# A retention, token-mixing and gating chain on one core: x made token-major by block transposes and transfers instead of on TensorE

## The edit

x is no longer transposed on TensorE. VectorE transposes it in blocks of 32x32 into `xt`, four transfers store the blocks' rows to a tensor in HBM, and one transfer loads them back as xn. Within a row the features then stand in another order, (group, tile, feature) instead of (tile, group, feature): the columns of w_theta are reordered on the host in the same way, and the ring's split reads and writes zr and zi through permuted views. The rounding of theta moves from VectorE to ScalarE (`store_whole`), and VectorE subtracts the constant and theta in one operation, which turns the fraction's sign; the sine's scale is negated for it. The bank that the transposes used serves as a second bank for theta. The identity leaves the table of constants.

```diff
--- before.py
+++ after.py
...
@@ -102,13 +103,12 @@
         gate = tok2.take("gate", [P, 2, HALF])
 
         small = Region(at_small, nc.sbuf_usable_end if isinstance(nc.sbuf_usable_end, int) else 229344)
-        TABLES = P + H + CHUNKS * H + (CHUNKS - 1) * PAIRS
+        TABLES = H + CHUNKS * H + (CHUNKS - 1) * PAIRS
         consts = small.take("consts", [P, TABLES])
-        ends = list(itertools.accumulate((P, H, CHUNKS * H, (CHUNKS - 1) * PAIRS)))
-        ident = consts[:, 0:ends[0]]
-        kdec = consts[:, ends[0]:ends[1]]
-        ksdec = consts[:, ends[1]:ends[2]].rearrange("p (c h) -> p c h", c=CHUNKS)
-        sdec = consts[:, ends[2]:ends[3]].rearrange("p (c m) -> p c m", c=CHUNKS - 1)
+        ends = list(itertools.accumulate((H, CHUNKS * H, (CHUNKS - 1) * PAIRS)))
+        kdec = consts[:, 0:ends[0]]
+        ksdec = consts[:, ends[0]:ends[1]].rearrange("p (c h) -> p c h", c=CHUNKS)
+        sdec = consts[:, ends[1]:ends[2]].rearrange("p (c m) -> p c m", c=CHUNKS - 1)
         gcol = small.take("gcol", [P, DT])
         bias = small.take("bias", [P, S])
         stats = small.take("stats", [P, NCH, 6])
@@ -135,6 +135,7 @@
         xh = a2.take("xh", [P, 2, D], F32R)
         xl = a2.take("xl", [P, 2, D], F32R)
         xn = a2.take("xn", [P, 2, D])
+        xt = a2.take("xt", [P, 2, GROUPS_OF_32, D // GROUPS_OF_32])
         frac = a2.take("frac", [P, 2, D])
         whole = a2.take("whole", [P, D])
         size = a2.take("size", [P, D])
@@ -144,7 +145,7 @@
         psum = [ctx.enter_context(nc.psum_tensor(f"bank{n}", [P, 2, BANK], F32)) for n in range(0, 8, 2)]
         banks = [psum[n // 2][:, n % 2, :] for n in range(8)]
         bank_scores, bank_y = banks[0:2], banks[4:6]
-        bank_state, bank_xn, bank_theta = banks[2], banks[6], banks[7]
+        bank_state, bank_theta = banks[2], banks[6:8]
         y = psum[2][:, :, 0:D // 2].rearrange("p r (a t) -> p a r t", t=P)
 
         sems = {}
...
@@ -287,6 +289,15 @@
             p = next(p for p in phases if p.name == name and p.b == b)
             return p.full0 + p.n_banks
 
+        def by_feature(r):
+
+            src = ring_tiles[r][0]
+            return src.rearrange("p (a m f) -> p m a f", m=DT, f=32) if r < 2 * B * CHUNKS else src
+
+        def ring_part(r, part):
+            part = ring[:, r % RING, part, 0:ring_tiles[r][0].shape[1]]
+            return part.rearrange("p (m a f) -> p m a f", m=DT, f=32) if r < 2 * B * CHUNKS else part
+
         evac_sem = {"act": act_evac, "dve": dve_evac}
 
 
@@ -326,6 +337,21 @@
                 src = theta_tiles[n][0] if n < DT else weights[n - DT][1]
                 sp.dma_start(stage[:, slot, 0:src.shape[1]], src).then_inc(stage_in[slot], 16)
 
+            def store_rows(i):
+
+                sp.wait_ge(xt_ready, i + 1)
+                for a in range(GROUPS_OF_32):
+                    sp.dma_start(rows_out[i].rearrange("(b t) (a f) -> a t b f", t=32, a=GROUPS_OF_32)[a],
+                                 xt[a * 32:(a + 1) * 32, i % 2, :, :]).then_inc(rows_stored[i % 2], 16)
+
+            def load_rows(i):
+
+                sp.wait_ge(rows_stored[i % 2], 16 * GROUPS_OF_32 * (i // 2 + 1))
+                if i >= 2:
+                    sp.wait_ge(zr_ready, i - 1)
+                    sp.wait_ge(zi_ready, i - 1)
+                sp.dma_start(xn[:, i % 2, :], rows_out[i]).then_inc(xn_arrived[i % 2], 16)
+
             load_scores(0)
             load_values(0)
             sp.dma_start(qdec[:, :, :], q_decay).then_inc(qdec_in, 16)
@@ -336,14 +362,19 @@
                 load_weight(n)
             load_values(2)
             for i in range(IN_SLOTS, NCH):
+                store_rows(i - 3)
                 load_scores(i)
                 load_values(i)
+                load_rows(i - 3)
                 if i == 4:
                     for n in range(DT, DT + PRE):
                         load_weight(n)
                 if i == 6:
                     sp.dma_start(gcol[:, :], g_ln).then_inc(late_in, 16)
                     sp.dma_start(bias[:, :], b_sg).then_inc(late_in, 16)
+            for i in range(NCH - 3, NCH):
+                store_rows(i)
+                load_rows(i)
             for n in range(DT + PRE, DT + len(weights)):
                 load_weight(n)
             for p in phases:
@@ -411,27 +442,18 @@
                                        start=(c == 0 and a == 0), stop=(a == 1), skip_group_check=True)
                 mm.then_inc(y_done, 1)
 
-            def x_rows(i):
-
-                pe.wait_ge(x_stored, i + 1)
-                if i == 0:
-                    pe.wait_ge(consts_in, 16)
-                if i >= 1:
-                    pe.wait_ge(xn_stored, i)
-                for m in range(DT):
-                    mm = pe.transpose(bank_xn[:, m * P:(m + 1) * P], x[:, m, i * P:(i + 1) * P], ident)
-                mm.then_inc(xn_done, 1)
-
             def theta(i):
                 pe.wait_ge(xl_ready, i + 1)
-                if i >= 1:
-                    pe.wait_ge(frac_ready, i)
+                if i == 0:
+                    pe.wait_ge(pe_warm, 1)
+                if i >= 2:
+                    pe.wait_ge(frac_ready, i - 1)
                 for m in range(DT):
                     if i == 0:
                         pe.wait_ge(wtheta_ready, m + 1)
                     hi, lo = xh[:, i % 2, m * P:(m + 1) * P], xl[:, i % 2, m * P:(m + 1) * P]
                     for n, (a, w) in enumerate(((hi, wtheta_hi), (hi, wtheta_lo), (lo, wtheta_hi))):
-                        mm = pe.matmul(bank_theta[:, :], a, w[:, m, :], start=(m == 0 and n == 0),
+                        mm = pe.matmul(bank_theta[i % 2][:, :], a, w[:, m, :], start=(m == 0 and n == 0),
                                        stop=(m == DT - 1 and n == 2))
                 mm.then_inc(theta_done, 1)
 
@@ -476,10 +498,8 @@
                         pe.wait_ge(state_ready, B * (CHUNKS - 1))
                     elif n in (4, 5):
                         pe.wait_ge(x_stored, NCH)
-                    elif n == 6:
-                        pe.wait_ge(xn_stored, NCH)
-                    elif n == 7:
-                        pe.wait_ge(frac_ready, NCH)
+                    elif n >= 6:
+                        pe.wait_ge(frac_ready, NCH - 7 + n)
 
                 if only is not None:
                     wait_tile(only)
...
@@ -520,16 +540,13 @@
                 if i != 2 and i % CHUNKS < CHUNKS - 1:
                     delta(i)
                 if i >= 2:
-                    x_rows(i - 2)
                     theta(i - 2)
                 if i == 2:
                     delta(i)
                 outputs(i)
 
             wide(phases[0], only=0)
-            x_rows(NCH - 2)
             theta(NCH - 2)
-            x_rows(NCH - 1)
             wide(phases[0], only=1)
             theta(NCH - 1)
             wide(phases[0], begun=2)
@@ -560,18 +577,18 @@
                 act.activation(xh[:, i % 2, :].rearrange("p (m t) -> p m t", m=DT), x[:, :, i * P:(i + 1) * P],
                                ACT.Copy).then_inc(xh_ready, 1)
 
-            def store_xn(i):
-                act.wait_ge(xn_done, i + 1)
-                if i >= 2:
-                    act.wait_ge(zr_ready, i - 1)
-                    act.wait_ge(zi_ready, i - 1)
-                act.activation(xn[:, i % 2, :], bank_xn[:, :], ACT.Copy).then_inc(xn_stored, 1)
+            def store_whole(i):
+
+                act.wait_ge(theta_done, i + 1)
+                if i >= 1:
+                    act.wait_ge(frac_ready, i)
+                act.activation(whole[:, :], bank_theta[i % 2][:, :], ACT.Copy, bias=ROUND).then_inc(whole_ready, 1)
 
             def sine(i):
                 act.wait_ge(frac_ready, i + 1)
                 if i >= 2:
                     act.wait_ge(zi_ready, i - 1)
-                act.activation(sin[:, i % 2, :], frac[:, i % 2, :], ACT.Sin, scale=TWO_PI).then_inc(sin_ready, 1)
+                act.activation(sin[:, i % 2, :], frac[:, i % 2, :], ACT.Sin, scale=-TWO_PI).then_inc(sin_ready, 1)
                 if i >= 1:
                     act.wait_ge(cos_ready, i)
                 act.activation(size[:, :], frac[:, i % 2, :], ACT.Abs).then_inc(size_ready, 1)
@@ -587,12 +604,13 @@
             def split(r):
 
                 src, (ready, count) = ring_tiles[r]
+                src = by_feature(r)
                 if EARLY <= r < RING:
                     act.wait_ge(y_done, NCH)
                 elif r >= RING:
                     act.wait_ge(*used(r - RING))
                 act.wait_ge(ready, count)
-                act.activation(ring[:, r % RING, 0, 0:src.shape[1]], src, ACT.Copy).then_inc(split_hi, 1)
+                act.activation(ring_part(r, 0), src, ACT.Copy).then_inc(split_hi, 1)
 
             def split_weight(n):
 
@@ -621,7 +639,7 @@
                     sine(i - 3)
                     cosine(i - 3)
                 if i >= 2:
-                    store_xn(i - 2)
+                    store_whole(i - 2)
```

(42 more changed lines are left out.)

## The computation

```python
def _attn_ref(q, k, v):                    # q, k, v: [2, 8, 768, 64]
    for t in range(S):
        state = gamma * state + outer(k[:, :, t], v[:, :, t])
        y[:, :, t] = scale * q[:, :, t] @ state

def _moe_ref(x, w_theta, w_tok_r, w_tok_i, w_ch):   # x: [2, 768, 512]
    theta = x @ w_theta
    zr, zi = x * cos(theta), x * sin(theta)
    u = x + einsum('ts,bsd->btd', w_tok_r, zr) + einsum('ts,bsd->btd', w_tok_i, zi)
    return u + maximum(u @ w_ch, 0)

def _moe2_ref(x, w_in, g_ln, w_sg, b_sg, w_out):
    u, v = split(gelu_tanh(x @ w_in))
    v_s = einsum('ts,bsd->btd', w_sg, layer_norm(v) * g_ln) + b_sg
    return x + (u * v_s) @ w_out
```

## The kernel as it stood

| | before |
|---|---|
| time, median of 3 | 374.57 us (374.5 to 374.84) |
| the profiled execution: time, span | 374.47 us, 372.7 us |
| TensorE matmul busy | 365.6 us (98%), x2488 |
| VectorE busy | 184.3 us (49%) |
| ScalarE busy | 118.6 us (32%) |
| GpSimd busy | 96.8 us (26%) |
| moved by DMA | 29.20 MB, mean 78 GB/s |
| mean granted TensorE clock | 1.00 of full speed |
| chain that ended last | TensorE 91%, GpSimd 3%, VectorE 2% |

### Profiler output for the unedited kernel

One profiled execution on the slowest core, in us unless ns is written; L12 is line 12 of the kernel. 1 busy time (PEld: TensorE's weight loads), 2 busy tenths in 40 slices (PEclk: granted clock), 3 DMA queues, 4 the chain that ended last, 5 costly groups with the idle time before them and its releaser, 6 DMA issues.

```text
span 372.7 us, 5947 instructions
## 1 busy us (share of the span) xinstructions
PE 365.6 (98%) x2488; PEld 342.1 (92%) x2488; DVE 184.3 (49%) x277; ACT 118.6 (32%) x189; POOL 96.8 (26%) x70
## 2 busy tenths in 40 slices
PE   7999999999899999999999999999999999999996
PEld 5788787889799999999999998998899999999996
DVE  3977776775792261122445451531451148266514
ACT  1455463547542111111042421463327111102100
POOL 2243854226895000000051610147015000000000
PEclk9999999999999999999999999999999999999999
DMA  8977466201444000000011410015000000000404
GB/s 275 391 294 245 136 196 198 117 2 43 133 129 135 1 3 0 0 2 0 2 59 57 127 42 2 0 32 167 0 2 0 0 2 0 2 0 3 146 23 171
DMA packets 15291, 29.20 MB, mean 78 GB/s; under 512 B 1824, under 2 KB 4000, under 8 KB 15264
## 3 DMA queue, kind: packets, MB, share of 16 engines
q1 hardware_dynamic: 15120, 28.71, 23.1%
q10 hardware_dynamic: 144, 0.10, 0.1%
HBM read 25.67 MB, written 3.15 MB: 77 GB/s over the span
## 4 chain that ended last, share of the span: by engine, by line
PE 91%; POOL 3%; DVE 2%; issue 1%; DMA 1%; ACT 1%; ACTq 0%; POOLq 0%
PE bank L460 73%; PE bank L434 8%; PE bank L409 3%; PE bank L371 3%; PE bank L403 2%; PE bank L422 2%; PE bank L386 2%; POOL wtok L824 1%; DMA consts<-in_tables 1%; POOL zr L818 1%; DVE wtheta_lo L675 1%; POOL ks L811 1%; DVE ring L719 1%; POOL cmask L837 0%; ACT cos L585 0%
## 5 line engine op out<-in xcount | busy, mean ns | idle before, releaser
L460 PE MATMUL bank<-wtok,ring 128*128 128x384 f32 x576 | 101.4, 335 | 1.6 <-DVE ring L719 1.5
L460 PEld LDWEIGHTS bank<-wtok,ring 128*128 128x128 f32 x576 | 99.8, 188 | 2.7 <-DVE ring L719 2.4
L460 PE MATMUL bank<-wsg_hi,ring 128*128 128x384 f32 x192 | 48.9, 334 | 0.0
L460 PEld LDWEIGHTS bank<-wsg_hi,ring 128*128 128x128 f32 x192 | 34.7, 188 | 0.0
L824 POOL TENSOR_TENSOR win_lo<-stage,win_hi 128x512 fp32r<-128x512 f32 x8 | 13.2, 1659 | 83.0 <-ACT win_hi L612 83.0
L719 DVE TENSOR_TENSOR ring<-x,ring 128x768 fp32r<-128x768 f32 x16 | 17.4, 1091 | 32.4 <-ACT ring L595 32.4
L460 PE MATMUL bank<-ring,wch_hi 128*128 128x384 f32 x128 | 32.5, 334 | 0.0
L460 PE MATMUL bank<-ring,wout_hi 128*128 128x384 f32 x128 | 32.5, 334 | 0.0
L460 PE MATMUL bank<-ring,win_hi 128*128 128x384 f32 x128 | 32.5, 334 | 0.0
L460 PE MATMUL bank<-wsg_lo,ring 128*128 128x384 f32 x96 | 32.1, 334 | 0.0
L460 PE MATMUL bank<-win_hi,ring 128*128 128x512 f32 x96 | 29.9, 389 | 0.0
(11 more groups left out here) (78 smaller groups left out, 576.3 us busy)
## 6 DMA issues: line engine op xcount, KB each, us to landing
q_in<-in_qT SPq DMA_DIRECT2D x12, 256.0 KB, 3.7
kT_in<-in_kT SPq DMA_DIRECT2D x12, 256.0 KB, 4.0
k_in<-in_k SPq DMA_DIRECT2D x12, 256.0 KB, 5.2
v_in<-in_v SPq DMA_DIRECT2D x12, 256.0 KB, 5.4
outT<-x SPq DMA_DIRECT2D x16, 192.0 KB, 1.9
stage<-in_w_tok_rT SPq DMA_DIRECT2D x6, 384.0 KB, 8.1
stage<-in_w_tok_iT SPq DMA_DIRECT2D x6, 384.0 KB, 3.0
stage<-in_w_sgT SPq DMA_DIRECT2D x6, 384.0 KB, 3.0
```

What stands on the lines that cost most here:

```text
L460: mm = pe.matmul(banks[n][:, 0:cols], still[a], move[w], start=(k == 0 and j == 0), stop=(k == p.k - 1 and j == 2))
```

## Forecast, written ahead of the run

The prediction took TensorE to bound the first 80 us. Its sum was 7.1 us saved on transposes, less 2.0 at the mix and 1.3 in stalls: 3.8 us faster, 370.8 us, range 368.0 to 374.4.

## On the chip

Change in run time: +1.1%.

| | before | after |
|---|---|---|
| time, median | 374.70 us | 378.76 us |
| lowest to highest | 374.50 to 376.02 us | 377.72 to 380.92 us |
| profiled execution: time, span | 374.47 us, 372.7 us | 377.72 us, 376.0 us |
| TensorE matmul busy | 365.6 us | 362.6 us |
| moved by DMA | 29.20 MB | 35.42 MB |

The ratio is 1.0111 with a 95% interval of 1.0087 to 1.0136: the change made the kernel 4.1 us slower, 1.1% and clear of the noise. The forecast was 370.8 us. The times given are medians of all executions; two slow ones, 719.84 us of the kernel with the loads first and 379.03 us of the one with loads first, weights early and the rounding on VectorE, count in them but not in the ratios.

What follows compares the result with a forecast made beforehand.

Steps and rivals of the forecast that it cites:

- TensorE is the limit of the front: First 80 us: TensorE never idles between tiles; removing four transposes, 0.59 us per tile, from twelve tiles saves 7.1 us.
- The block transpose fits on VectorE: Beside TensorE: one to two 0.69 us passes make VectorE 5.3 to 6.0 us per tile, against a 6.1 us tile.
- Stalls of about 1.3 us in the first tiles: First tiles: stores queue ahead of the next tile's loads, issued some 5 us later; about 1.3 us lost in all.
- The way to a slower end that the prediction named: Loads held behind transpose and stores come 1 us late in nine tiles, giving 378.5 us; chance of slower 0.14.
- The added traffic: Transfers add 0.5 MB written and read per tile, where DMA engines already work at 0.81 and 282 GB/s.
- 2.0 us are given back at the mix: Start of the token mix: ScalarE must first wait for the last theta and copy it; the chain starts 2.0 us later.
- GpSimd's 5.89 us of splitting: Token mix: this splitting follows ScalarE's three weight tiles, and TensorE waits 1.53 us for what hangs on it.
- All that follows is unchanged work: After the chain at the token mix: everything is TensorE work that does not change; no further gain or loss counted.

## Review

### Why the prediction was wrong

The prediction was 370.8 us, 3.8 us faster; the kernel became 4.1 us slower (378.76 us), outside the range of 368.0 to 374.4. **The main cause is order, not work.** The stores of x's rows, which wait for the block transpose, were put ahead of the next tile's loads in the one queue. TensorE then waits for k, and that eats the whole saving of the front: at the last theta the kernel is level with the kernel before. With the loads put first, and each load of rows one tile later, it is 4.4 us ahead there and took 374.18 us. The second cause lies at the token mix. There TensorE's wait grew from 1.53 to 3.76 us behind ScalarE's list and the late weights, and the lower clock after it cost more, in all 3.3 us in place of the 2.0 forecast. With the loads first, the weights early and one ring tile split ahead of the rounding, the same change took 369.78 us.

- *TensorE is the limit of the front and is freed of 12 x 0.59 = 7.1 us.* The limit was right, the size wrong. A tile shrank from 6.68 to 6.27 us where no load was waited for, so the twelve are worth about 12 x 0.40 = 4.8 us. The row of the transposes overlapped theta's first matmul, which began 0.41 us after them.
- *The block transpose fits on VectorE at one to two passes.* Right: 0.70 us each, about one pass. With the rounding back on VectorE too, loads first, weights early and the ring tile early, VectorE was busy 9.96 of 10 us. The front's tiles still took 6.27 us, but the first ring tiles were split late, the mix began 3.1 us later (78.49 us against 75.39), and the kernel took 372.91 us instead of 369.78.
- *Stalls of about 1.3 us in the first tiles, because the stores wait in the queue ahead of the loads.* This is the step that failed. From the fourth to the twelfth tile the kernel took 52.95 us; with the loads first 49.16. So late loads cost 3.8 us in these eight tiles alone, more than the 3.0 us that they gained. I had seen the queue's order and put it down as some 5 us of delay that mostly fits. I had not followed one tile to its need. k of the eighth tile was issued at 42.78 us instead of 34.32 and landed about 4.6 us later; TensorE was ready for GpSimd's product of it at 47.93 and got it at 48.48. With the loads first this k was issued at 38.28, and TensorE never waited for it. The way to a slower end that the prediction named, loads 1 us late in nine tiles, is what happened, at about half that size.
- *The added traffic.* As bytes it is harmless: the same transfers added to the kernel before, behind its loads, cost 0.35 us (374.91 us), and its eight tiles took 52.20 us against 52.18. Cut down to 8-byte pieces in the late place the kernel still took 376.65 us. Of the 3.79 us in the front 1.85 are the place alone, and 1.94 go only with the bytes, each from one profiled execution.
- *2.0 us are given back at the mix, where ScalarE's three weight tiles now come behind the last theta's copy.* The size was right for the wait (2.2 us more), and so was the step of ScalarE waiting for the last theta: the rounding moved alone, in the kernel before, cost 3.2 us (377.82 us). But GpSimd's 5.89 us of splitting were not what TensorE waited for. It was the third ring tile, last in ScalarE's list. GpSimd's part in it is smaller: VectorE's subtraction for this tile took 1.72 us beside it, and 0.68 us for the first two. Moved ahead of the rounding, the third tile takes these 3.2 us away (372.16 us, against 372.60 with the tile moved and the rounding on VectorE). The prediction also missed that the weights' loads now stand behind the last row transfers. That alone holds the mix as long: with the rounding back on VectorE and all else as changed TensorE waited 4.30 us and the kernel took 379.12 us.
- *All that follows is unchanged work.* The work was, the clock was not. After the wait of 3.76 us most of 4 us ran at the lower of TensorE's two levels (granted 0.55 and 0.60), 1.7 us by the rows. From TensorE's restart to the end it needed 1.2 us more than before.

In the two profiled executions this adds up. The mix begins 0.9 us later than before (79.15 against 78.25). The last two tiles without transposes make that good, so the last theta ends level with before. Then come 2.1 us of later restart and 1.2 us of slower rest, in all 3.3 us, the difference of the spans (376.0 and 372.7).

Against the forecast, which had the span 3.8 us shorter, that is 7.1 us. The transposes' removal was worth 4.4 us up to the last theta, taken with the loads first, and not 7.1 (2.7 us): TensorE's products behind that theta began at 84.58 us there, against 88.97 before and 88.97 after. Late loads took those 4.4 us back and not 1.3 (3.1 us). The mix and the clock cost 3.3 us and not 2.0 (1.3 us). The medians lie another 0.8 us further apart than the profiled executions (4.1 against 3.3 us); the slowest execution of the kernel after, 380.92 us, had a mean granted clock of 0.986 against 0.995, but what its waits were is not on record.

What stays open: of the 1.94 us that go with the bytes in the late place, how much is slower landing of the loads and how much the longer wait for the stores before the rows are loaded. Both are there in the profiles: without the bytes k landed 3.9 us after its issue in place of 4.6 (medians), and SyncE waited 3.2 us in all for the stores in place of 5.7. No run tries them apart. Nor was the changed order at the mix tried with the loads still late, or the stores on a second queue.

### What to carry to other kernels

When work moves from a busy engine to transfers, look first at what stands behind those transfers in their queue: one that waits for a late result holds every load after it, and here that cost more (3.8 us in eight tiles) than the engine gained (3.0 us), while the bytes alone cost 0.35 us. Price the removed work by the distance between its neighbours' starts (0.40 us), not by its row (0.59 us). Where an engine runs a fixed list, follow what its new entry waits for, and put what is long ready ahead of it: one ring tile moved gave 2.0 us in the kernel before and 4.2 us in the changed one (373.97 to 369.78 us).

### What the runs showed of the hardware

- A block transpose of 128x512 in float32 took 0.70 us on VectorE, with a strided source and a strided target, as long as a plain pass (0.69 us).
- After TensorE waits of 3.58 to 4.30 us at the mix the mean granted clock from 90 to 100 us was 0.83 to 0.93. After waits of 1.53 us, 1.40 us and, in one profile, 2.37 us it stayed at 1.00. In another profile, of an execution of 379.03 us, the same wait of 2.37 us at the start of the mix went with 0.94 from 70 to 80 us and 0.72 from 80 to 90; why the two differ is open. In the kernel after the wait of 3.76 us cost 1.7 us more than its length.
- From 10 to 20 us the DMA engines moved 390 GB/s in the kernel before and 391 with the loads first; in the kernel after, with 512-byte stores and loads mixed, they moved 275 to 330 GB/s between 20 and 60 us at a share of 0.86 to 1.00.
- One transfer took SyncE about 0.43 us to issue, and the four stores of a tile occupied the queue for 1.75 to 2.50 us.
- VectorE passes with two SBUF inputs took 2.24 and 2.28 us beside a GpSimd pass, and 0.65 to 0.69 us with GpSimd idle.
